# Clustered attention and two MLPs on one core: the attention rewritten with the values stationary in two column halves

## The chip, the cores and the metric

The kernel runs on one core of a Trainium2 chip. Its time is device microseconds of that core; a run is one execution of the whole program. A profile is one execution taken by the hardware profiler, with a span from the first to the last instruction.

## The reference

Batch 2, 8 heads, sequence 768, head size 64, 16 clusters; all in float32.

```python
q_assign = np.argmax(np.einsum('bhsd,hcd->bhsc', q_n, c_n), axis=-1)
k_assign = np.argmax(np.einsum('bhsd,hcd->bhsc', k_n, c_n), axis=-1)
mask = q_assign[:, :, :, None] == k_assign[:, :, None, :]
scores = np.where(mask, scale * np.matmul(q, k.transpose(0, 1, 3, 2)), -1000000000.0)
scores = scores - np.max(scores, axis=-1, keepdims=True)
attn = np.exp(scores)
attn = attn / (np.sum(attn, axis=-1, keepdims=True) + 1e-09)
attn_out = np.matmul(attn, v)
...
g = xn @ w_gate                               # xn: RMS-normalised rows, 1536 x 512
x = (g * sigmoid(g) * (xn @ w_val)) @ w_out   # d_ff 1536
h = x @ w_in                                  # d_ff 2048
out = (s * relu(h) ** 2 + b) @ w_out2
```

Query and key attend to each other only if the same centroid is nearest to both. A query whose cluster has no key gets the mean of all values.

## The kernel before

**Layout.** There are 16 heads (batch times heads). Scores stand transposed in PSUM: 128 keys down, 384 queries across, so a head has 12 units u, six key tiles kt for each half e of the queries. Values are split into a rounded high part and a rest, so that a score is the sum of two fp32r products of 384 columns (L908, L909): q and k rounded with sixteen one-hot rows, a penalty row for each cluster and the row of maxima (`qx`, `kx`), and the rests against the rounded parts (`qy`, `ky`).

**One head on TensorE (`main`, L895).** For each unit: one or two maxima products of the *next* head (`maxima`, L884, placed by `MAX_UNITS`), two score products, an extra (cluster product of the head after next, L868; sum of values, L876; turn of the maxima, L880), and the weighted sum of the unit three units back (`pv`, L836). There p is stationary, 128x128 three times, and the values move, 64 columns with a column of ones in front for the denominator; in plain f32 each product is two records, so a unit has six (L845). At the end of each half three fallback products (L852) add the mean of the values for queries without keys.

**The other engines.** ScalarE takes exp of each unit (L480) into one of six buffers and rounds q and k (L464, L466). VectorE reduces each maxima product (L631), works out the nearest clusters (L641 to L691, with two subtractions on POOL, L390 and L396), the fallback (L662 to L676) and the final division (`finish`, L616 to L620) into `x_all`, rows of tokens. POOL makes the rests of q and k (L409, L411). SP issues all transfers in program order; the transposed one-hot and penalty rows go from `rows_t` to four DMAs (L300), the row of maxima by one (L306).

**Order.** All engines walk the same list of heads, written out by hand with semaphores; `PE_AT`, `ACT_AT`, `DVE_AT` and `MAX_SLOTS` say at which unit an extra stands. Heads 4 to 11 are a hardware loop of four, the others are written out. An engine works its list strictly in order, and a wait holds up all that is behind it.

**The MLPs.** Tokens go in three groups of 512. At L926 a group's normalised rows are transposed on TensorE (sixteen records, L930), rounded and split (L511, L743). Then 12 steps of the first and 16 of the second MLP follow, each a set of fp32r products of 512 columns (L963 to L1003), with each weight tile split into a high part (ScalarE) and a rest (VectorE).

## Time and profile before

| | |
|---|---|
| median of 3 runs | 907.37 us (904.29 to 911.59) |
| profiled execution, span | 914.6 us |
| TensorE busy | 869.6 us (95%) |
| VectorE, ScalarE, POOL busy | 584.1, 325.4, 85.3 us |
| chain that ended last | TensorE 88%, VectorE 5%, issue 5% |
| first score product | 35.8 us |
| first MLP product | 347.2 us |
| mean granted TensorE clock | 0.959 of full speed |

The granted clock is the clock that TensorE was given, as a share of 2.4 GHz; 0.50 is 1.2 GHz. A start in a row is in us from the start of the span, and in square brackets behind a row stands the idle time of the engine before it and what ended it. TensorE's ends are modelled, so starts are the safer reading. The profiled execution is 7.2 us longer than the median of the runs; differences are laid on the median.

### The profile page before, as it was taken

To read this page: it belongs to the slowest core of one execution; us is meant where nothing else is said; L and a number is where in the kernel's file an instruction comes from. 1 tells how busy PE (TensorE), PEld (TensorE's weight loads), DVE (VectorE), ACT (ScalarE), POOL (GpSimd) and SP (SyncE) were. 2 spreads that over 40 slices of the span, in tenths; PEclk is the share of its full clock that TensorE was granted. 3 is DMA by queue.
4 is the path that set the end of the run, shared out by engine and by line. 5 is a ranking of instruction groups with operands and counts; after the bars stand their busy time and mean duration, and the time that the engine had idled before them with its cause. 6 is when DMAs were issued, how large, how long until landed. Compare 5 with 4: busy or idle time off the path is not lost.

```text
span 914.6 us, 14656 instructions
## 1 busy us (share of the span) xinstructions
PE 869.6 (95%) x4497; PEld 746.6 (82%) x4497; DVE 584.1 (64%) x1150; ACT 325.4 (36%) x576; POOL 85.3 (9%) x97
## 2 busy tenths in 40 slices
PE   1799999989999999999999999999999999999997
PEld 0589889879899897888788888887888888878886
DVE  5865665766878766544676665555866654557664
ACT  2233333443544455222333342223433332233332
POOL 5322222222322200000000000000000000000000
PEclk9986776997999999999999999999999999999999
DMA  5643333453454221232222343222223333222221
GB/s 132 157 93 78 80 79 79 85 116 78 87 104 88 52 79 45 94 103 80 70 93 93 121 155 113 82 79 69 92 100 111 136 125 103 92 67 95 92 92 57
DMA packets 72951, 85.58 MB, mean 94 GB/s; under 512 B 43632, under 2 KB 43728, under 8 KB 72912
## 3 DMA queue, kind: packets, MB, share of 16 engines
q1 hardware_dynamic: 72912, 85.13, 33.3%
q8 instruction: 17, 0.28, 0.1%
q14 instruction: 22, 0.18, 0.1%
HBM read 69.27 MB, written 3.15 MB: 79 GB/s over the span
## 4 chain that ended last, share of the span: by engine, by line
PE 88%; DVE 5%; issue 5%; ACT 0%; DVEq 0%; POOL 0%; DMA 0%; SPq 0%; ACTq 0%; POOLq 0%
PE psum L845 13%; PE psum L963 7%; PE psum L969 7%; PE psum L964 7%; PE psum L893 5%; PE psum L981 5%; PE psum L998 5%; PE psum L982 5%; PE psum L987 5%; PE psum L999 5%; PE psum L1003 5%; PE psum L908 4%; PE psum L909 4%; PE psum L942 3%; PE psum L947 3%
## 5 line engine op out<-in xcount | busy, mean ns | idle before, releaser
L845 PEld LDWEIGHTS psum<-v_rows,p_all 128*128 128x128 f32 x1152 | 172.8, 213 | 5.6 <-issue 3.7
L845 PE MATMUL psum<-v_rows,p_all 128*128 128x65 f32 x1152 | 168.9, 288 | 0.0
L480 ACT ACTIVATE p_all<-psum 128x384 f32<-128x384 f32 x192 | 93.8, 488 | 183.7 <-PE psum L909 182.2
L631 DVE TENSOR_REDUCE m_half<-psum 128x1 f32<-128x384 f32 x192 | 100.7, 552 | 61.9 <-PE psum L893 56.5
L963 PE MATMUL psum<-qkx,wi_hi 128*128 128x512 f32 x288 | 112.5, 391 | 0.0
L964 PE MATMUL psum<-qkx,wi_lo 128*128 128x512 f32 x288 | 112.1, 389 | 0.0
L763 DVE TENSOR_TENSOR raw_a<-gated,psum 128x512 f32<-128x512 f32 x36 | 24.8, 688 | 124.5 <-ACT gated L520 124.5
L893 PE MATMUL psum<-qkx 128*128 128x384 f32 x192 | 77.4, 461 | 26.9 <-DVE m_half L631 17.3
L451 ACT ACTIVATE wo_hi<-wo_raw 128x512 fp32r<-128x512 f32 x84 | 53.1, 632 | 107.2 <-PE psum L1003 67.4
L789 DVE TENSOR_TENSOR raw_a<-gated 128x512 f32<-128x512 f32 x48 | 33.2, 692 | 71.6 <-ACT gated L542 71.6
L908 PE MATMUL psum<-qkx 128*128 128x384 f32 x192 | 78.9, 411 | 0.0
L520 ACT ACTIVATE gated<-psum 128x512 f32<-128x512 f32 x36 | 21.6, 600 | 159.3 <-PE psum L969 159.3
L594 DVE TENSOR_TENSOR wi_lo<-wi_raw,wi_hi 128x512 fp32r<-128x512 f32 (+1 forms) x84 | 76.7, 914 | 2.1 <-ACT wi_hi L444 2.1
L969 PE MATMUL psum<-qkx,wi_hi 128*128 128x512 f32 x288 | 77.0, 389 | 0.0
L981 PE MATMUL psum<-y_hi,wi_hi 128*128 128x512 f32 x192 | 75.4, 393 | 0.3
L998 PE MATMUL psum<-wo_hi,h_hi 128*128 128x512 f32 x192 | 75.1, 391 | 0.0
L982 PE MATMUL psum<-y_hi,wi_lo 128*128 128x512 f32 x192 | 74.8, 390 | 0.0
L999 PE MATMUL psum<-wo_lo,h_hi 128*128 128x512 f32 x192 | 74.8, 389 | 0.0
L909 PE MATMUL psum<-qy,ky 128*128 128x384 f32 x192 | 71.0, 370 | 0.0
L893 PEld LDWEIGHTS psum<-qkx 128*128 128x128 f32 x192 | 38.1, 224 | 37.4 <-DVE m_half L631 27.0
L444 ACT ACTIVATE wi_hi<-wi_raw 128x512 fp32r<-128x512 f32 (+1 forms) x84 | 67.8, 807 | 2.1 <-DMA wi_raw<-w_dram 2.0
L963 PEld LDWEIGHTS psum<-qkx,wi_hi 128*128 128x128 f32 x288 | 54.1, 188 | 12.1 <-ACT qkx L511 1.0
(113 smaller groups left out, 1385.0 us busy)
## 6 DMA issues: line engine op xcount, KB each, us to landing
wo_raw<-w_dram SPq DMA_DIRECT2D x84, 256.0 KB, 3.1
wi_raw<-w_dram SPq DMA_DIRECT2D x36, 512.0 KB, 3.6
wi_raw<-w_dram SPq DMA_DIRECT2D x48, 256.0 KB, 2.7
raw_a<-qk_dram SPq DMA_DIRECT2D x16, 384.0 KB, 4.7
raw_qk<-q_k_dram SPq DMA_DIRECT2D x16, 384.0 KB, 4.5
v_rows<-v_dram SPq DMA_DIRECT2D x16, 192.0 KB, 4.5
qkx<-rows_t SPq DMA_DIRECT2D x64, 48.0 KB, 2.1
qy<-qkx SPq DMA_DIRECT2D x16, 192.0 KB, 2.5
```

Source lines behind the costliest of these rows:

```text
L631: d.tensor_reduce(m_half[:, t // 2, t % 2:t % 2 + 1], ps_max[t % NM], AX.X, ALU.max).then_inc(max_taken, 1)
L845: last = t.matmul(ps_pv[e][:, j, 0:VW], p_all[u % NP_][:, q], v_rows[x][:, kt, :], start=(kt == 0 and j == 0), stop=False, skip_group_chec ...
L893: t.matmul(ps_max[w % NM], qx[(x + 1) % NX][:, P * j:P * j + P], kx[(x + 1) % NX][:, HALF * f:HALF * f + HALF], start=True, stop=True).the ...
L908: t.matmul(ps_scores[u % NS], kx[x][:, k], qx[x][:, q], start=True, stop=False)
L909: t.matmul(ps_scores[u % NS], ky[p][:, k], qy[p][:, q], start=False, stop=True).then_inc(scored, 1)
L963: t.matmul(bank, wi_hi[par][:, q], x_hi[:, c, :], start=(c == 0), stop=False)
L964: t.matmul(bank, wi_lo[par][:, q], x_hi[:, c, :], start=False, stop=False)
L969: last = t.matmul(bank, wi_hi[par][:, q], x_lo[:, c, :], start=False, stop=(c == DT - 1))
L981: t.matmul(psum[:, par, :], wi_hi[par][:, q], y_hi[:, c, :], start=(c == 0), stop=False)
L982: t.matmul(psum[:, par, :], wi_lo[par][:, q], y_hi[:, c, :], start=False, stop=False)
L998: t.matmul(psum[:, 4 + r, :], h_hi[par][:, q], wo_hi[par][:], start=first, stop=False)
L999: t.matmul(psum[:, 4 + r, :], h_hi[par][:, q], wo_lo[par][:], start=False, stop=False)
```

## The change

Only the attention and the way from it to the MLPs are new; the MLP products and their order are kept.

- **Weighted sums.** `pv(h, kt)` takes both halves of the queries at once. The values of a key tile (128x64) are stationary and p moves, 384 columns for each half; the half e = 0 goes to PSUM partitions 0 to 63, e = 1 to 64 to 127. The output of a head stays transposed and goes by two DMAs (`place_x`) into `x_t`, features down.
- **Denominators.** POOL adds the first five p tiles of a head (`add`, four a head, 128x768); TensorE multiplies ones (64 columns) with that sum and with the sixth tile (`denominators`); ScalarE copies the result with the epsilon added (`take_den`), VectorE takes the reciprocal of 128x384 and multiplies (`finish`).
- **Fallback** products, the sum of values and what prepares them are removed; so are the transposes ahead of the MLPs.
- **Maxima** are taken over 768 keys at once, in one pair of PSUM banks: six pairs of products and six reductions a head (`maxima`, `take_max`).
- **Clusters** are worked out for two heads at once: a cluster product at kt 4 of even heads, three operations of 128x384 on POOL, three activations on ScalarE, four operations on VectorE; the rows are placed by `place_first` (12 DMAs a pair) and `place_second` (4).
- PSUM bank 7 is shared by the denominators, the turned maxima and the cluster product.
- Group 0's squares, root and normalisation stand inside heads 10 to 14; those of groups 1 and 2 inside the MLPs, with four one-column products (`sum_squares`), four that widen the result (`widen_rr`), and POOL for squares and rests.
- All 16 heads and the three token groups are written out.

```diff
+            def place_first(G):
+                p = G % 2
+                wait(sp, scored, U * (2 * G - 2))
+                sp.wait_ge(cl_dve, 4 * G + 4)
+                for t, c in ((q1[p], 0), (k1[p], NCL)):
+                    for g in range(NG):
+                        sp.dma_start(t[D:D + NCL, :, TG * g:TG * g + TG].bitcast(F32),
+                                     rows_t[32 * g + c:32 * g + c + NCL]).then_inc(placed1[p], DMA)
+                sp.wait_ge(rounded, 2 * G + 2)
+                sp.dma_start(q1[p][0:D].bitcast(F32), hi[0:D].bitcast(F32)).then_inc(placed1[p], DMA)
+                sp.dma_start(k1[p][0:D].bitcast(F32), hi[D:P].bitcast(F32)).then_inc(placed1[p], DMA)
+                sp.dma_start(k1[p][KR - 1:KR].bitcast(F32), hi[P - 1:P].bitcast(F32)).then_inc(placed1[p], DMA)
+                sp.wait_ge(lowered, 2 * G + 2)
+                sp.dma_start(q1[p][KR - 1:KR].bitcast(F32), lo[D - 1:D].bitcast(F32)).then_inc(placed1[p], DMA)
...
+            def place_m(h):
+                sp.wait_ge(m_copied, h + 1)
+                sp.dma_start(q2[h // 2 % 2][D - 1:D, h % 2, :].bitcast(F32).rearrange("o (j r) -> o j r", r=P),
+                             m_row_t[0:KT, :]).then_inc(m_in[h % 2], DMA)
+            def place_x(h):
+                b, hh = divmod(h, H)
+                row = D * (hh % 2)
+                sp.wait_ge(x_set, h + 1)
+                for e in range(2):
+                    sp.dma_start(x_t[row:row + D, hh // 2, S * b + HALF * e:S * b + HALF * e + HALF],
+                                 x_h[h % 2][D * e:D * e + D, :]).then_inc(x_out[h % 2], DMA)
...
+            def add(h, i):
+                pool.wait_ge(exped, U * h + 2 * i + 2)
+                if i == 1:
+                    wait(pool, den_done, h - 1)
+                    first = p_of(h, 0)
+                else:
+                    pool.wait_ge(added, NADD * h + i - 1)
+                    first = acc[h % 2]
+                g.tensor_tensor(acc[h % 2][:], first[:], p_of(h, i)[:], ALU.add).then_inc(added, 1)
...
+            for h in range(FIRST, BH):
+                G = (h + 3) // 2
+                pairs = 0 <= G < NPAIR
+                if h % 2 == 1 and pairs:
+                    below_max(G)
+                if live(h):
+                    add(h, 1)
+                if h % 2 == 1 and pairs:
+                    ranked(G)
+                if h % 2 == 0 and pairs and h >= -2:
+                    rest(G, 0)
+                if live(h):
+                    add(h, 2)
+                if h % 2 == 0 and pairs and h >= -2:
+                    rest(G, 1)
+                if h % 2 == 1 and pairs:
+                    below_first(G)
+                if live(h):
+                    add(h, 3)
...
+                if live(h):
+                    add(h, 4)
...
+            def take_den(h):
+                act.wait_ge(den_done, h + 1)
+                wait(act, rden_set, h)
+                s.activation(den[:], psum[:, 7, 0:HALF], ACT.Identity, bias=eps_col[:, 0:1]).then_inc(den_taken, 1)
...
+                for kt in range(KT):
                     if live(h):
+                        exp(h, kt, 0)
+                    if kt == 4 and live(h - 1):
+                        take_den(h - 1)
+                    if live(h):
+                        exp(h, kt, 1)
+                    if pairs and kt == 1:
+                        sign_of_max(G)
+                    if pairs and kt in (3, 4):
+                        round_heads(G, kt - 3)
+                    if pairs and kt == 5:
+                        one_hot(G)
...
+            def take_max(h, w):
+                dve.wait_ge(max_scored, KT * h + w + 1)
+                d.tensor_reduce(m_row[:, w:w + 1], ps_max, AX.XY, ALU.max).then_inc(max_taken, 1)
...
+            def finish(h):
+                dve.wait_ge(den_taken, h + 1)
+                wait(dve, x_set, h)
+                d.reciprocal(rden[:], den[:]).then_inc(rden_set, 1)
+                dve.wait_ge(rden_set, h + 1)
+                wait(dve, x_out[h % 2], 2 * DMA * (h // 2))
+                d.tensor_tensor(x_h[h % 2][:], psum[:, 5 + h % 2, 0:HALF], rden[:], ALU.mult).then_inc(x_set, 1)
...
+            for h in range(FIRST, BH):
+                GE, GO = (h + 4) // 2, (h + 3) // 2
...
+                if live(h + 1):
+                    for w in range(KT):
+                        take_max(h + 1, w)
...
+                if odd:
+                    first_max(GO)
+                if live(h + 1):
+                    copy_m(h + 1)
+                if even:
+                    cluster_max(GE)
...
+                if live(h - 1):
+                    finish(h - 1)
+                if odd:
+                    turn_rows(GO)
...
+            def scores(h, kt, e):
+                G, i, p = h // 2, h % 2, h // 2 % 2
+                n = U * h + 2 * kt + e
+                if kt == 0 and e == 0:
+                    pe.wait_ge(placed2[p], (G // 2 + 1) * N_P2)
+                    pe.wait_ge(m_in[i], (G + 1) * DMA)
+                wait(pe, exped, n - NS + 1)
+                k, q = slice(P * kt, P * kt + P), slice(HALF * e, HALF * e + HALF)
+                t.matmul(psum[:, n % NS, 0:HALF], k1[p][0:KR, i, k], q1[p][0:KR, i, q], start=True, stop=False)
+                t.matmul(psum[:, n % NS, 0:HALF], k2[p][:, i, k], q2[p][:, i, q], start=False, stop=True
+                         ).then_inc(scored, 1)
...
+            def maxima(h, w):
+                G, i, p = h // 2, h % 2, h // 2 % 2
+                if w == 0:
+                    pe.wait_ge(placed1[p], (G // 2 + 1) * N_P1)
+                wait(pe, max_taken, KT * h + w)
+                for f in range(2):
+                    last = t.matmul(ps_max[:, f, :], q1[p][0:KR, i, P * w:P * w + P],
+                                    k1[p][0:KR, i, HALF * f:HALF * f + HALF], start=True, stop=True)
+                last.then_inc(max_scored, 1)
+            def pv(h, kt):
+                G, i = h // 2, h % 2
                 if kt == 0:
+                    wait(pe, x_set, h - 1)
+                    pe.wait_ge(v_in[G % 2], (G // 2 + 1) * DMA)
+                pe.wait_ge(exped, U * h + 2 * kt + 2)
+                for e in range(2):
+                    last = t.matmul(psum[D * e:D * e + D, 5 + h % 2, 0:HALF], vv[G % 2][:, i, kt, :],
+                                    p_of(h, kt)[:, HALF * e:HALF * e + HALF], start=(kt == 0), stop=(kt == KT - 1))
                 last.then_inc(pv_unit, 1)
+            def denominators(h):
+                wait(pe, m_copied, min(h + 2, BH))
+                if h % 2 == 0 and (h + 4) // 2 < NPAIR:
...
+                pe.wait_ge(added, NADD * (h + 1))
+                for src, first in ((acc[h % 2], True), (p_of(h, KT - 1), False)):
+                    for e in range(2):
+                        last = t.matmul(psum[D * e:D * e + D, 7, 0:HALF], ones[:, 0:D], src[:, HALF * e:HALF * e + HALF],
+                                        start=first, stop=not first)
+                last.then_inc(den_done, 1)
+            def turn_m(h):
+                pe.wait_ge(max_taken, KT * (h + 1))
+                if h == 0:
+                    pe.wait_ge(cl_dve, 5)
+                wait(pe, den_taken, h - 1)
+                t.transpose(ps_m, m_row[:], ident[:]).then_inc(m_turned, 1)
...
+            MAX_A, MAX_B = {0: 0, 1: 2, 3: 5}, {0: 1, 1: 3, 2: 4}
...
+            def slot(h, kt):
+                if live(h):
+                    scores(h, kt, 0)
+                if kt == 4 and live(h + 1):
+                    turn_m(h + 1)
+                if live(h + 1) and kt in MAX_A:
+                    maxima(h + 1, MAX_A[kt])
+                if live(h):
+                    scores(h, kt, 1)
+                hp, kp = divmod(KT * h + kt - LAG, KT)
+                if live(hp):
+                    pv(hp, kp)
+                if kt == 3 and live(h - 1):
+                    denominators(h - 1)
+                if kt == 4 and h % 2 == 0 and (h + 4) // 2 < NPAIR:
+                    cluster((h + 4) // 2)
+                if live(h + 1) and kt in MAX_B:
+                    maxima(h + 1, MAX_B[kt])
...
+            for h in range(FIRST, BH):
+                for kt in range(KT):
+                    slot(h, kt)
+            for kt in range(KT - LAG, KT):
```

## Rows read from the trace of the kernel before

**Rows 1.** windows view: busy us (count) per engine, granted clock, DMA share, GB/s.

```profile
60.70:84.40 23.70, 23.68 (x100) 22.47 (x100) 10.48 (x28) 5.57 (x12) 3.81 (x4) 0.50 0.31 66
...
217.70:302.90 85.20, 81.61 (x615) 75.78 (x614) 68.97 (x178) 41.32 (x83) 23.39 (x20) 1.00 0.44 90
...
303.10:306.30 3.20, 3.20 (x15) 3.20 (x13) 1.95 (x5) 0.49 (x1) 0.00 (x0) 0.50 0.67 125
```

**Rows 2.** TensorE in order of time, one head: start, us, engine, line, operation.

```profile
169.06 0.50 PE L852 MATMUL psum<-fallback,qkx 128*128 128x66 f32 x3
...
184.10 0.34 PE L909 MATMUL psum<-qy,ky 128*128 128x384 f32 x1
...
184.27 0.78 PE L845 MATMUL psum<-v_rows,p_all 128*128 128x65 f32 x6
...
184.86 0.60 PE L893 MATMUL psum<-qkx 128*128 128x384 f32 x2
...
186.23 0.50 PE L852 MATMUL psum<-fallback,qkx 128*128 128x66 f32 x3
```

**Rows 3.** TensorE around one cluster product, and the tile view of that product.

```profile
180.04 0.33 PE L909 MATMUL psum<-qy,ky 128*128 128x384 f32 x1
...
180.30 0.53 PE L868 MATMUL psum<-raw_a,cen_head 128*32 128x192 f32 x8
...
180.76 0.88 PE L845 MATMUL psum<-v_rows,p_all 128*128 128x65 f32 x6
...
L868 PE MATMUL psum<-raw_a,cen_head x8: 326/338/350, 180.3 to 180.5; 128*32 128x192 f32 x8
```

**Rows 4.** all engines in order of time, a product and its readers.

```profile
171.64 0.34 PE L909 MATMUL psum<-qy,ky 128*128 128x384 f32 x1
...
172.09 0.49 ACT L480 ACTIVATE p_all<-psum 128x384 f32<-128x384 f32 x1 [0.54 <-PE psum L909]
...
172.37 0.55 DVE L631 TENSOR_REDUCE m_half<-psum 128x1 f32<-128x384 f32 x1
...
172.97 0.44 PE L893 MATMUL psum<-qkx 128*128 128x384 f32 x1 [0.15 <-DVE m_half L631]
```

**Rows 5.** groups by line and shape: busy us, mean ns, idle before.

```profile
L631 DVE TENSOR_REDUCE m_half<-psum 128x1 f32<-128x384 f32 x192 | 100.7, 552 | 61.9 <-PE psum L893 56.5 <-issue 4.8
...
L641 DVE STREAM_TRANSPOSE cl_t<-psum 128x192 f32<-128x192 f32 x16 | 6.1, 382 | 3.1 <-PE psum L868 2.7
...
L618 DVE RECIPROCAL rden<-den 128x3 f32<-128x3 f32 x32 | 5.6, 176 | 1.1
...
L729 DVE RECIPROCAL rrms<-rms 128x6 f32<-128x6 f32 x1 | 0.2, 192 | 2.9 <-ACT rms L493 2.9
...
L588 DVE RECIPROCAL cen_n<-cen_n 128x1 f32<-128x1 f32 x1 | 0.2, 163 | 0.0
...
L409 POOL TENSOR_TENSOR k_lo<-raw_qk,qkx 64x768 f32<-64x768 f32 x16 | 29.6, 1847 | 15.9 <-PE psum L909 14.6 <-issue 0.7 <-POOL cl_d L396 0.5
```

**Rows 6.** in order of time: late one-hot, two of five idle pieces.

```profile
100.50 1.55 DVE L682 TENSOR_SCALAR q_hot<-cl_d 128x192 f32<-128x192 f32 x1
...
59.07 0.44 PE L893 MATMUL psum<-qkx 128*128 128x384 f32 x1 [1.65 <-DVE m_half L631]
...
301.00 0.44 PE L893 MATMUL psum<-qkx 128*128 128x384 f32 x1 [1.65 <-DVE m_half L631]
```

**Rows 7.** in order of time: the start of the attention and its end.

```profile
16.71 2.73 SPq L300 DMA_DIRECT2D qkx<-rows_t  x4
...
20.93 0.69 PE L893 MATMUL psum<-qkx 128*128 128x384 f32 x1 [9.02 <-DMA qkx<-rows_t]
...
35.77 0.69 PE L908 MATMUL psum<-qkx 128*128 128x384 f32 x1
...
345.28 1.94 PE L930 MATMUL psum<-ident,xn 128*128 128x128 f32 x16 [1.19 <-DVE xn L736]
...
347.18 0.50 PE L963 MATMUL psum<-qkx,wi_hi 128*128 128x512 f32 x1
```

More of the change, by code:

```diff
@@ L125, in attention_and_mlps @@
[L125 to L135 removed]
+        ps_max = psum[:, 3:5, 0:HALF]
@@ L150, in attention_and_mlps @@
+        exped, pv_unit, added, den_done, den_taken = (sem(n) for n in (
+            "exped", "pv_unit", "added", "den_done", "den_taken"))
+        rden_set, x_set = sem("rden_set"), sem("x_set")
         G_TOK = 4 * P
@@ L342, in group @@
                 store(g)
-            groups(sp, group)
-            sp.wait_ge(stored, 1 + NG_TOK * 4 * DMA)
+            for g in range(NG_TOK):
+                group(g)
+            sp.wait_ge(stored, NG_TOK * 4 * DMA)
         @block.gpsimd
@@ L416, in _, with by_side @@
-            heads(pool, main)
+            g.memset(ones[:], 1.0).then_inc(const, 1)
+            for c in range(NCL):
+                last = g.memset(ramp[:, c:c + 1], float(NCL - c) / 32.0)
+            last.then_inc(const, 1)
+            g.memset(eps_col[:], EPS_SUM).then_inc(const, 1)
+            g.memset(big_col[:], BIG).then_inc(const, 1)
+            pool.wait_ge(const, N_CONST)
+            wide = [P, 4 * JT, NCL]
+            def by_side(t):
+                return t[:].rearrange("p h j (s c) -> p (h j s) c", c=NCL)
@@ L550, in pair2 @@
                             round_wo(g + 1, 0, 0)
-                for j in range(2):
+                for j in range(4):
                     pair2(j)
-                    if more(g):
-                        round_x(g + 1, j)
-                with act.Fori(2, F2 // 2 - 1) as j:
+                    if more(g) and j == 0:
+                        root(g + 1)
+                    if more(g) and j in (2, 3):
+                        for c in range(2 * j - 4, 2 * j - 2):
+                            round_x(g + 1, c)
+                with act.Fori(4, F2 // 2 - 1) as j:
                     pair2(j)
@@ L560, in group_act @@
                 for r in (0, 2):
-                    act.wait_ge(stored, 1 + g * 4 * DMA)
+                    wait(act, stored, g * 4 * DMA)
                     s.activation(o_sb[r], psum[:, 4 + r, :], ACT.Copy).then_inc(o_act, 1)
-            for half in range(2):
-                round_x(0, half)
-            squares()
-            groups(act, group_act)
+            for g in range(NG_TOK):
+                group_act(g)
         @block.vector
@@ L917, in _ @@
[L917 to L931 removed]
+            def scores(h, kt, e):
+                G, i, p = h // 2, h % 2, h // 2 % 2
+                n = U * h + 2 * kt + e
+                if kt == 0 and e == 0:
[6 more added lines that the diff above has]
+                         ).then_inc(scored, 1)
@@ new lines, in sum_squares, with widen_rr @@
+            def sum_squares(gr, bank):
+                pe.wait_ge(sq_pool, sq_steps(gr))
+                for j in range(4):
+                    last = t.matmul(psum[:, bank, j:j + 1], sq[0][:, P * j:P * j + P], ones[:, 0:1], start=True,
+                                    stop=True)
+                last.then_inc(summed, 1)
+            def widen_rr(gr, bank):
+                pe.wait_ge(rr_set, gr + 1)
+                for j in range(4):
+                    last = t.matmul(psum[:, bank, P * j:P * j + P], rr[:, j:j + 1].broadcast_to([P, P]), ident[:],
+                                    start=True, stop=True)
+                last.then_inc(rr_wide, 1)
```

894 lines of the change are left out of this document (354 added, 540 removed).

## Prediction

> **What bounds the kernel now.** I read the granted clock by stretch first, then TensorE's order of time inside one head, then the idle pieces of TensorE with their releasers, then the prices of the other engines' instructions. From 360 us on TensorE is busy without a break and at full clock, and the change leaves those products as they are: the question lies in the attention, from the first score at 35.8 us to the first product of the MLPs at 347.2 us [rows 7], 311 us for 16 heads. In an undisturbed head one fallback group follows the next but one after 17.2 us [rows 2]; TensorE is the limit, and one unit's six weighted-sum records take 0.59 us beside 0.34 us for its two score products. Only part of the heads run so. Five stretches, 75 us together, ran at the lower clock of 1.2 GHz (first and last of the five, with an undisturbed stretch at 2.4 GHz, in [rows 1]). Before each fall TensorE had stood idle for 1.65 us or more in one piece, behind a maximum on VectorE (five such pieces, first and last in [rows 6]); the 1.19 us before the transposes [rows 7] were followed by no fall. What made VectorE late is seen in [rows 6]: the one-hot line took 1.55 us where a subtraction on POOL ran beside it.
>
> **What the new PE order costs, at full clock.** A product of 384 columns is 0.17 us behind another [rows 2]; a score half S or a maximum M (two products) is 0.345.
> - The weighted sums (12 x 0.59 = 7.1 us a head) and two fallback groups (about 0.35 each) go. In their place come six calls pv, each with two 64-column halves. That halves run side by side is seen in the cluster product, which uses four column groups: its eight records, two passes of 192 columns, all begin within 0.2 us, and the next product comes 0.46 us after the first; but the array is entered 0.26 us after the product before it instead of 0.17 [rows 3]. So 0.09 to enter, 0.46 - 0.09 = 0.37 for two passes of 192, hence about 0.70 for two of 384, and about 0.2 to drain and to load the next weights unhidden: 1.0 us a call. Ends: 0.55 (384 columns a pass at 0.17) and 1.6 (halves one after the other). I take 1.0, scaled from the nearest row. Six make 6.0 us.
> - Denominators (ones times the Pool's sum and times the last p): four such passes, 1.4 us (0.7 to 2.8 by the same ends).
> - Scores 12 x 0.345 = 4.1, maxima 6 x 0.345 = 2.1, turn 0.15, as before; the cluster product of two heads, 0.8, falls into even heads.
> Work: 13.75 us in an odd head, 14.55 in an even one.
>
> **The waits it adds.** From a product's start to its reader's start is 0.45 us, and from a maximum's end to TensorE 0.05 [rows 4].
> - The maxima share one pair of banks. A reduction of 384 takes 0.55 us, of 768 then about 0.95 (0.40 more, 1 ns an element). From one M to the next: 0.17 + 0.45 + 0.95 + 0.05 = 1.62 us. Where only S stands between (second to third maximum, fifth to sixth), 0.69 us are covered and TensorE waits 0.93. Twice a head: 1.9 us.
> - turn_m(h+1) at kt 4 waits for den_taken, and ScalarE takes that behind exp(h, 4, 0), whose score was issued just ahead: 0.45 + 0.49 + about 0.5 + 0.05 - 0.17 = 1.3 us a head. Behind it stand the second half of the scores, pv and the cluster product.
> Even head 17.8 us, odd 16.95 us.
> - VectorE comes late to the next head. After the cluster product of an even head, which ends 2.0 us before the head does, it does: start 0.35, transpose of 384 about 0.58 (0.38 for 192), reduction 0.55, reciprocal of 384, product 0.55, with 0.25 between them. The reciprocal is the one unseen price: 128x3 takes 176 ns and 128x1, 128x6 are nearly the same [rows 5], so the rows bound it by the 0.55 us of a reduction below and, at 176/3 ns an element, far above. The slope is nearer than either end: 6 more or fewer elements move it by about 28 ns, say 5.6 ns each (192 ns less 163 ns over five), 2.3 us. So VectorE is free 4.6 - 2.0 = 2.6 us into the odd head, its first maximum is done at 3.55, and the second M, due at 1.93 (two S, one M, one pv), waits 1.6 us. At the other end (0.55 us) this wait is gone. From odd to even, without cluster work ahead of it, 0.2 us.
> A pair: 17.8 + 0.2 + 16.95 + 1.6 = 36.5 us, 18.3 a head: more than the 17.2 of an undisturbed head now.
>
> The Trainium skill has a price for the same thing: VectorE: DVE Perf Modes, section First, the fixed hardware budget, says that reciprocal is an iterative divide with a repeat count of 8. At the 0.96 GHz of that page's table this is, as an estimate, 3.2 us for 384 elements; the sum below would come out 11 us later by it.
>
> **What hides the rest.** POOL gets four adds of 128x768 a head: 1.85 us each as for 64x768 [rows 5], with three cluster steps (half of that for 384 elements) and two subtractions a pair 10.6 us a head, under 18: covered, and denominators are read only at kt 3 of the next head. No SBUF-to-SBUF scalar operation of VectorE is left beside it, so the 1.55 us case of [rows 6] goes. ScalarE: 12 x 0.49 plus about 2.2, 8 us a head, covered but for the wait above. SP: place_first issues 12 DMAs a pair at 0.68 us (four take 2.73, [rows 7]), place_second 4, all ahead of place_m; the row of maxima is copied about 3.2 us before the head ends, and with 0.7 to issue and 1.5 to land (20.93 less 16.71 and 2.73, [rows 7]) this cover is thin, about 1 us.
>
> **Ends of the stage.** The first maximum came 4.2 us after the first of four row DMAs [rows 7]; now 12 stand there: 8 x 0.68 = 5.4 us later, the rest of the start about as long: first score at 41 instead of 35.8. Heads 0 to 11 are six pairs, 219 us; heads 12 to 14 without cluster work 17 each, 51; the last, without maxima, 11.5 and two calls pv of 1.0; 3 us for group 0's squares and normalisation, now inside heads 10 to 14. In all 286.5: the MLPs begin at 327.5. The idle 1.19 and the 1.9 us of transposes ahead of the MLPs [rows 7] are gone in this. Denominators and reciprocal of head 15 stand behind the first step: +2. Against 347.2 this is -18 us, if the clock holds.
>
> **The clock.** The wait of 1.6 us at the start of each odd head, with 0.93 more just behind it, is the kind of idle piece that all five falls followed. I take one fall a pair, six, each 15 us long as the mean of the five. At 1.2 GHz all products double: 28 us for a head (25.5 of work, 2.5 of waits left), so 15 us cost 15 x (1 - 18.3/28) = 5.2 us, six 31. Sum: -18 + 31 = +13 us. The profiled span is 914.6, the median 907.4; laid on the median: 920 us.
>
> **Rivals.**
> - **The clock holds** (not slower). If the waits stay at 1.2 us or under, as when the reciprocal is under 1.9 us, no stretch falls: 907 - 18 = 889; with the late wait gone too, another 11 less, 878. For: idle of 1.19 us did nothing. Against: 1.6 is nearer to 1.65, and the next wait follows at once.
> - **VectorE is the bound**: reciprocal dearer, 3.2 us. Late waits 2.5 and 1.1 us, 11 us in six pairs, and falls certain: 931; with stretches as long as the longest now, 24 us, 950.
> - **The halves do not overlap**: pv 1.6, denominators 2.8, +5 us a head, of which waits absorb perhaps one: 907 - 18 + 64 = 953 without any fall, more with. It decides from a call of about 1.25 us up. Against: [rows 3].
> - **Shorter waits everywhere**, PE work alone: pv at 0.55 would take 43 us off; waits are then longer, so I give it little: 850 to 865.
>
> **Numbers.** Chances: forecast 0.46 (a quarter of it with few or short falls, within 1%), clock holds 0.38 (a fifth of it within 1%), VectorE 0.06, no overlap 0.06, shorter waits 0.04. About 1%, 9 us, is what a measurement of this kernel can tell. Faster: 0.31 + 0.04, and 0.01 of the forecast's low end: 0.36. Same: 0.12 + 0.07 = 0.19. Slower: 0.45. Range 868 (half way between 878 and the shortest) to 960 (both bad cases' lower part); forecast alone 905 to 940.
>
> **What would show it.** pv's records pairwise together and about 1.0 us from S to the next M; two idle pieces of 0.9 us a head behind maxima, one of 1.3 before the turn, released by ScalarE; RECIPROCAL near 2.3 us; the second maximum of odd heads released by VectorE; clock falls behind it. Records of pv one after the other, a fed TensorE at 14 us a head, or a row of maxima that lands late would make the prediction wrong.

## The result and the profile after

The changed kernel takes 943.7 us (median of four runs, 939.0 to 947.6) beside 909.5 us for the kernel before in the same session: ratio 1.042 [1.035, 1.048], slower. The ratio is of the fast executions; a slow one of the kernel before (918.6 us) is not in it. The forecast was 920, in a range of 868 to 960; 943.7 lies inside that range, but above the 905 to 940 given for the forecast alone. Its working was laid against the profiled spans, 914.6 before and 945.8 after, so the two are compared there (us; the forecast's terms are those of the prediction):

| stretch | before | forecast | after |
|---|---|---|---|
| first score product | 35.8 | 41 | 42.3 |
| heads 0 to 11 | | 219 + 31 = 250 | 248.0 |
| heads 12 to 14 | | 51 | 60.1 |
| head 15 to the first MLP product | | 16.5 | 14.8 |
| first MLP product at | 347.2 | 358.5 | 365.2 |
| from there to the end | 567.4 | 569.4 | 580.6 |
| span | 914.6 | 928 | 945.8 |

Two stretches went wrong, heads 12 to 14 (+9) and the MLPs (+11). The rest of the miss against the medians, 5 us, is that the profiled run of before stood 7 us above its median and that of after 2.

TensorE of the kernel after in order of time, the four places of heads where the table is cut, and the first product of the MLPs:

```profile
42.34 0.66 PE L780 MATMUL psum<-q,k 81*128 81x384 f32 x1 [2.30 <-DMA q<-m_row_t]
...
290.34 0.42 PE L780 MATMUL psum<-q,k 81*128 81x384 f32 x1
...
350.40 0.45 PE L780 MATMUL psum<-q,k 81*128 81x384 f32 x1
...
365.19 0.50 PE L923 MATMUL psum<-x_hi,q 128*128 128x512 f32 x1
```

Next TensorE inside head 2 and at the start of head 3, where the prediction's prices and waits can be read:

```profile
86.41 0.62 PE L790 MATMUL psum<-k,q 81*128 81x384 f32 x2
86.86 0.34 PE L780 MATMUL psum<-q,k 81*128 81x384 f32 x1
87.04 0.34 PE L781 MATMUL psum<-q,k 128*128 128x384 f32 x1
...
93.40 0.34 PE L781 MATMUL psum<-q,k 128*128 128x384 f32 x1
94.89 0.27 PE L826 MATMUL psum<-ident,m_row 128*32 128x128 f32 x1 [1.14 <-ACT den L432]
...
97.66 0.34 PE L781 MATMUL psum<-q,k 128*128 128x384 f32 x1
97.93 0.87 PE L801 MATMUL psum<-p_all,vv 128*64 128x384 f32 x4
98.72 0.44 PE L780 MATMUL psum<-q,k 81*128 81x384 f32 x1
...
102.30 0.73 PE L790 MATMUL psum<-k,q 81*128 81x384 f32 x2 [1.46 <-DVE m_row L599]
```

A pv call (L801, four records) stands between a score product at 97.66 and the next at 98.72. Less the 0.17 us by which one product of 384 columns follows another, it costs 0.89 us. The tile view of this one call shows its records beginning two by two, a pair at 97.9 and a pair at 98.3:

```profile
L801 PE MATMUL psum<-p_all,vv x2: 537/537/537, 97.9 to 97.9; 128*64 128x384 f32 x2
L801 PE MATMUL psum<-p_all,vv x2: 486/486/486, 98.3 to 98.3; 128*64 128x384 f32 x2
```

Each turning of the maxima (L826) waits 1.14 us for ScalarE's copy of the denominators (4.65 us once, in head 5), and the second maximum of head 3 waits 1.46 us for VectorE. VectorE in the same stretch says why:

```profile
97.15 0.58 DVE L617 STREAM_TRANSPOSE cl_t<-psum 128x384 f32<-128x384 f32 x1 [1.68 <-PE psum L836]
97.77 0.55 DVE L619 TENSOR_REDUCE cl_max<-cl_t 128x24 f32<-128x384 f32 x1
98.24 2.54 DVE L609 RECIPROCAL rden<-den 128x384 f32<-128x384 f32 x1
100.82 0.56 DVE L612 TENSOR_TENSOR x_h<-psum,rden 128x384 f32<-128x384 f32 x1
101.30 0.95 DVE L599 TENSOR_REDUCE m_row<-psum 128x1 f32<-128x768 f32 x1
```

ScalarE had copied the denominators by 94.7, but the reciprocal stood behind the cluster maxima, which waited for the cluster product. The first maximum of head 3 was taken only at 101.3. Behind this wait the clock fell. The windows view (busy us and count per engine, granted clock, DMA share, GB/s) has it beside an undisturbed stretch, and the MLPs:

```profile
62.00:102.60 40.60, 33.93 (x182) 18.05 (x175) 22.14 (x25) 16.82 (x35) 21.65 (x15) 1.00 0.34 87
102.60:116.30 13.70, 12.88 (x36) 7.12 (x36) 5.25 (x6) 3.52 (x8) 5.46 (x5) 0.50 0.70 185
...
365.20:940.00 574.80, 569.05 (x2488) 461.63 (x2487) 352.81 (x534) 180.42 (x281) 30.10 (x22) 1.00 0.28 95
```

There were six such stretches ahead of the MLPs, 78.7 us together: from 102.6, 188.0, 228.9 and 269.9, each 13.7 us and each behind a wait of 1.45 to 1.46 us like the one shown; from 157.3 behind a wait of 4.65 us that a transfer caused; and from 327.9 (17.1 us) behind one of 1.35 us in head 14. Before, it was 75 us in five [rows 1, 6]. The waits of 2.74 and 2.72 us in the MLPs were followed by no fall here.

### The profile page after: what moved, and what is told of

Read it like the earlier page. It is cut to its first block, busy times and chain, and to the rows that moved or that the text cites. A ratio compares the mean times of both kernels' runs of the same rounds, so it can differ in the third digit from the quotient of the medians.

```text
span 945.8 us, 11283 instructions
## 1 busy us (share of the span) xinstructions
PE 853.1 (90%) x3729; PEld 610.8 (65%) x3729; DVE 521.0 (55%) x726; ACT 314.7 (33%) x550; POOL 206.1 (22%) x158
## 4 chain that ended last, share of the span: by engine, by line
PE 81%; DVE 10%; ACT 2%; issue 2%; DMA 2%; SPq 1%; POOL 0%; DVEq 0%; ACTq 0%; POOLq 0%
PE psum L801 7%; PE psum L923 7%; PE psum L929 7%; PE psum L924 7%; PE psum L790 6%; PE psum L941 4%; DVE m_row L599 4%; PE psum L956 4%; PE psum L942 4%; PE psum L957 4%; PE psum L947 4%; PE psum L961 4%; PE psum L902 3%; PE psum L903 3%; PE psum L907 3%; PE psum L780 3%
## 5 line engine op out<-in xcount | busy, mean ns | idle before, releaser
L599 DVE TENSOR_REDUCE m_row<-psum 128x1 f32<-128x768 f32 x96 | 91.7, 955 | 105.5 <-PE psum L790 105.5
L923 PE MATMUL psum<-x_hi,q 128*128 128x512 f32 x288 | 114.1, 396 | 2.7 <-DVE k L647 2.7
L924 PE MATMUL psum<-x_hi,k 128*128 128x512 f32 x288 | 114.1, 396 | 0.0
L790 PE MATMUL psum<-k,q 81*128 81x384 f32 x192 | 70.4, 454 | 48.2 <-DVE m_row L599 31.4
L801 PE MATMUL psum<-p_all,vv 128*64 128x384 f32 x384 | 96.8, 589 | 0.0
L339 POOL TENSOR_TENSOR acc<-acc,p_all 128x768 f32<-128x768 f32 x48 | 88.0, 1834 | 37.7 <-ACT p_all L426 37.4
L780 PE MATMUL psum<-q,k 81*128 81x384 f32 x192 | 79.6, 415 | 5.5 <-ACT p_all L426 3.1
L647 DVE TENSOR_TENSOR k<-raw,q 128x512 fp32r<-128x512 f32 (+1 forms) x84 | 78.6, 936 | 8.6 <-ACT q L477 8.6
L929 PE MATMUL psum<-x_lo,q 128*128 128x512 f32 x288 | 78.8, 396 | 0.0
L523 ACT ACTIVATE p_all<-psum 128x512 f32<-128x512 f32 x36 | 21.6, 600 | 159.9 <-PE psum L929 159.9
L781 PE MATMUL psum<-q,k 128*128 128x384 f32 x192 | 72.5, 377 | 0.0
L780 PEld LDWEIGHTS psum<-q,k 81*128 81x128 f32 x192 | 41.5, 216 | 35.8 <-issue 22.5
```

The source lines that it names most:

```text
L339: g.tensor_tensor(acc[h % 2][:], first[:], p_of(h, i)[:], ALU.add).then_inc(added, 1)
L599: d.tensor_reduce(m_row[:, w:w + 1], ps_max, AX.XY, ALU.max).then_inc(max_taken, 1)
L647: d.tensor_tensor(wi_lo[par][:, 0:cols], wi_raw[par][:, 0:cols], wi_hi[par][:, 0:cols].bitcast(F32), ALU.subtract).then_inc(wi_rest, 1)
L780: t.matmul(psum[:, n % NS, 0:HALF], k1[p][0:KR, i, k], q1[p][0:KR, i, q], start=True, stop=False)
L781: t.matmul(psum[:, n % NS, 0:HALF], k2[p][:, i, k], q2[p][:, i, q], start=False, stop=True).then_inc(scored, 1)
L790: last = t.matmul(ps_max[:, f, :], q1[p][0:KR, i, P * w:P * w + P], k1[p][0:KR, i, HALF * f:HALF * f + HALF], start=True, stop=True)
```

## The experiments

The first theory: **the six falls of the clock come from the one late maximum of the odd heads**, and what remains is in the MLPs. The rivals: the falls come from the many short waits, or from this load as such; or VectorE is the bound and any wait taken away comes back.

**1. VectorE finishes a head first.** Of the VectorE loop:

```
                if live(h - 1):
                    finish(h - 1)
+               if even:
+                   cluster_max(GE)
```

(and the same two lines gone from ahead of it).

> Edit: in even heads VectorE divides the head before last (reciprocal 2.54 us and product 0.56 us) ahead of the cluster maxima (0.58 + 0.55 us) instead of behind them. Theory 1 (the six falls of the granted clock come from the 1.46 us in which TensorE waits for the second maximum of an odd head, because the reciprocal starts only at 98.24 behind the cluster maxima): the reciprocal starts near 95.5, the second maximum no longer waits, at most one or two stretches at 0.5 are left (the one behind the late DMA of head 6 among them), first MLP product near 328, whole time 899 to 912 us. Rival A (the falls come from the many short waits of every head, 1.14 us ahead of the turned maxima and twice 0.70, not from this one): the 1.46 us go, the falls stay, 930 to 940 us. Rival B (the wait only changes place, the cluster maxima now being late for the first maxima of the odd head): 940 to 948 us.

Measured: 926.6 us, ratio to before 1.021 [1.014, 1.028], first MLP product at 348.2. The 1.46 us are gone in every odd head, and five stretches at 0.5 are left ahead of the MLPs, 41 us together (two more, of 3.4 us each, stand at the MLPs' waits of 2.74 and 2.71 us). Four of the five stand at another wait, in odd heads 3, 5, 7 and 9: TensorE, then ScalarE, in order of time:

```profile
114.29 0.27 PE L826 MATMUL psum<-ident,m_row 128*32 128x128 f32 x1 [3.19 <-ACT den L432]
...
112.45 0.84 ACT L440 ACTIVATE hi<-raw 128x768 fp32r<-128x768 f32 x1 [3.47 <-DMA k<-lo]
113.20 0.47 ACT L426 ACTIVATE p_all<-psum 128x384 f32<-128x384 f32 x1
113.57 0.57 ACT L432 ACTIVATE den<-psum,eps_col 128x384 f32<-128x384 f32 x1
```

ScalarE's rounding of the next pair (L440) overwrites the tile that a transfer of the last pair still reads. With shorter heads it comes too early, and the denominators stand behind it. In the kernel after the same had happened once, as the 4.65 us wait. None of the three times held: the late maximum was gone, and most of the falls stood at another wait.

**2. The turned maxima in another bank.**

```
-        ps_m = psum[0:32, 7, 0:P]
+        ps_m = [psum[0:32, 5 + i, 512 - P:512] for i in range(2)]
...
-                wait(pe, den_taken, h - 1)
+                wait(pe, m_copied, h)
```

> Edit: the turned maxima go to columns 384 to 511 of the two banks of the head sums instead of the bank of the denominators, so that the transpose no longer waits until ScalarE has taken the denominators (the bank of the denominators gets waits of its own in the denominators and the cluster product). The order on VectorE stays that of the kernel after. Theory 1: the 1.14 us ahead of the transpose go in all 16 heads, everything in a head moves up by as much, the 1.46 us and the falls stay: 924 to 932 us. Rival A (falls from the short waits of every head): the falls become fewer as well, 890 to 915 us. Rival C (the 1.14 us are given back, since VectorE, not this wait, sets the length of a head): 938 to 946 us.

Measured: 938.6 us, ratio 1.034 [1.023, 1.045]. That is rival C's time, but not for its reason: undisturbed odd heads fell from 16.9 to 15.6 us, so VectorE did not set their length, but eleven stretches at 0.5 ahead of the first MLP product took more than half of it back (first product at 357.1 instead of 365.2). Theory 1 had expected the falls to stay as they were; with the wait gone there were more.

**3. Both.**

> Edit: both of these edits. Theory 1: neither the 1.14 us nor the 1.46 us, at most two falls, first MLP product near 312, 880 to 895 us, below the kernel before. Rival A: like one of the two alone, whichever removes the falls, 885 to 915 us. Rival B or C: above 920 us.

Measured: 939.0 us, ratio 1.036 [1.025, 1.047], first MLP product at 349.2, eight falls ahead of it; theory 1's 880 to 895 is excluded. ScalarE waits here too for the transfer (3.41 us at 110.74), the reciprocal behind it starts at 112.47, and the second maximum waits 1.51 us at 117.00.

**4. The place of x.**

```
+        gap = sb("gap", [P, 8])
         x_hi, x_lo = sb("x_hi", ...
```

> Edit: 32 unused bytes ahead of the two tiles of rounded and remaining x, so that these start at byte 32 of a 64-byte line as the weights' tiles do, instead of at byte 0; nothing else. Theory P (the steps of 232 and 235 ns between the in1 products, where before had 227, come from where the moving tile lies against the weights' tile): steps of 227 in all four groups, first MLP product unmoved at 365, whole time 5 to 8 us less, 935 to 939 us. Rival Q (they come from other engines' traffic or from the instruction stream): steps stay at 232 to 235 and the time at 941 to 947 us.

Measured: 939.6 us, ratio 1.033 [1.025, 1.042]; first MLP product at 365.8, MLPs 575.9 us instead of 580.6. The groups view (busy us, mean ns of one), first the kernel after:

```profile
L923 PE MATMUL psum<-x_hi,q 128*128 128x512 f32 x288 | 114.1, 396 | 2.7 <-DVE k L647 2.7
L929 PE MATMUL psum<-x_lo,q 128*128 128x512 f32 x288 | 78.8, 396 | 0.0
```

and with 32 bytes put ahead of the tiles:

```profile
L924 PE MATMUL psum<-x_hi,q 128*128 128x512 f32 x288 | 112.4, 390 | 2.7 <-DVE k L648 2.7
L930 PE MATMUL psum<-x_lo,q 128*128 128x512 f32 x288 | 77.0, 389 | 0.0
```

From one start to the next the medians of these products, whose moving operand is x, were 232 to 235 ns, and are 227 here, as before. The products right behind them (L902, L903), whose own tiles did not move, had 230 to 232 and have 227 too; all others had 227 throughout. So the place of x is the cause, as theory P says, and the MLPs are 4.7 us shorter, though a fall of 3.4 us stood in them that the kernel after did not have; the whole time is just above theory P's 935 to 939. By the kernels' lists of tiles, counted from a multiple of 64 bytes, x starts at byte 0 in the kernel after and the weights at byte 32, in before both at byte 0; here both at byte 32.

**5. The rounding later as well.** Experiment 1, and on ScalarE:

```
-                    if pairs and kt in (3, 4):
-                        round_heads(G, kt - 3)
+                    if pairs and G and kt == 5:
+                        round_heads(G, 0)
+                    if h % 2 == 0 and 0 < (h + 2) // 2 < NPAIR and kt == 0:
+                        round_heads((h + 2) // 2, 1)
```

> Edit: VectorE finishes a head ahead of the cluster maxima (as in the first run), and ScalarE rounds the next pair's heads at the end of the odd head and in the first step of the even one, instead of in steps 3 and 4 of the odd head, where that first run had it waiting 3.4 us for the transfer of the rests to the operand tiles (and TensorE behind it). Theory 1, as the first run leaves it (a fall of the clock follows one wait of TensorE of more than about 1.3 us, whoever causes it: VectorE in the kernel after, ScalarE behind that transfer in the first run): at most three stretches at 0.5 ahead of the MLPs, those behind the waits of the last three heads, first MLP product 325 to 336, whole time 900 to 914 us. Rival A (the clock falls at this load whatever single waits there are): five or more stretches, 918 us or more. Rival D (the later rounding makes the pair's tiles late): new waits of TensorE for q and k, 925 us or more.

Measured: 912.1 us, ratio 1.006 [1.002, 1.010]; first MLP product at 329.0; no fall from 61 to 293 us, and two between that and the MLPs:

```profile
61.00:293.00 232.00, 196.90 (x1027) 105.43 (x1027) 132.15 (x146) 102.23 (x212) 137.85 (x88) 1.00 0.44 110
293.00:303.20 10.20, 9.79 (x27) 4.86 (x27) 2.87 (x3) 2.47 (x6) 2.93 (x3) 0.50 0.46 165
```

Theory 1 as this run has it (a fall follows one long wait, whoever causes it) holds for the kernel after, and rival A does not. TensorE is busy 85% of the long stretch, much as in the undisturbed part of the kernel after (84%), and each head still has its 1.14 us and twice 0.70 us; without the longer waits the clock stays up. The other executions agree: the mean granted clock of the whole program was 0.989 or more in all ten, 0.972 or less in the four of the kernel after. Heads 2 to 10 take 17.87 and 16.89 us. Of the 36 us by which the first MLP product comes earlier, odd heads 3, 7, 9 and 11 give 6.6 to 7.3 each and head 5, which had waited for the transfer, 7.3.

**6. This and the turned maxima.**

> Edit: as the run before, and the turned maxima in the banks of the head sums, so that the transpose does not wait for the denominators. Theory 1: heads of 15.6 and 17.0 us, two of the three waits of a head gone, first MLP product 306 to 320, 880 to 898 us. Rival A (falls from the two waits of 0.70 us that are left, or from the load): five or more stretches at 0.5, 900 to 920 us. Rival E (the transfers of a pair, some 4 MB in two heads, do not keep up with heads of 16.3 us): waits for DMA in the odd heads, 905 us or more.

Measured: 913.9 us, ratio 1.011 [1.007, 1.016]: the 1.14 us are gone in all heads and nothing is gained. The first MLP product stands at 331.6. Heads of 15.6, 16.1 and 17.0 us are there, but heads 2, 3, 4, 10 and 11 take 17.6 to 20.1, each with a fall. What precedes the first fall, at 83.2, is not one long wait:

```profile
81.15 0.62 PE L794 MATMUL psum<-k,q 81*128 81x384 f32 x2 [0.56 <-DVE m_row L603]
82.82 0.66 PE L794 MATMUL psum<-k,q 81*128 81x384 f32 x2 [0.71 <-DVE m_row L603]
```

The odd head is now so short that its reciprocal makes the next even head's second maximum late, by 0.56 us. This pair stands in five even heads. In heads 2, 4 and 10 a fall followed, in 6 and 8 none; the fall of head 3 at 103.7 had only a single wait of 0.69 us ahead of it. So it does not take one wait above 1.3 us, and theory 1 was too narrow there. Seven falls and 913.9 us are what rival A forecast; its reason, the two waits of 0.70 us or the load, is tested in experiment 9, which keeps both. TensorE waited nowhere in the heads for a transfer, so rival E is out.

**7. The MLPs' two waits.** Heads as in the kernel after; the gap of experiment 4; `place_x(BH - 1)` on SyncE behind the first four loads of weights; and on GpSimd:

```
                 pool.wait_ge(summed, gr)
+                wait(pool, outs_done, ST * (gr - 1) + 1 if gr > 1 else 0)
```

> Edit: heads as in the kernel after; in the MLPs 32 unused bytes ahead of the tiles of x (as in the fourth run), the last head's two stores of x behind the first four loads of weights in SyncE's order instead of ahead of them, and GpSimd's squares of the last token group one step of the next group's first MLP later instead of in the middle of the second MLP. Theory P: steps of 227 ns, neither the wait of 2.74 us near 381 nor that of 2.72 us near 527, MLPs of 563 to 566 us instead of 580.6, whole time 926 to 934 us. Rival Q (these waits have other causes and come back at the next step): MLPs of 569 to 577 us, 934 to 941 us.

Measured: 929.2 us, ratio 1.031 [1.022, 1.040]; MLPs 568.0 us, 12.6 less than in the kernel after, and near the 567.4 of before. (Its first MLP product came at 352.8: in this second execution of the heads of the kernel after, in one session with experiment 5, falls followed the late maxima of the same four heads and the transfer in head 5 again. In experiment 4, a third one, the late maximum of head 9 was followed by none.) What the two waits had been, in the kernel after: SyncE, TensorE, then VectorE and GpSimd.

```profile
365.31 12.17 SPq L213 DMA_DIRECT2D x_t<-x_h  x4
377.52 0.59 SPq L219 DMA_DIRECT2D raw<-w_dram  x1
...
383.92 0.49 PE L923 MATMUL psum<-x_hi,q 128*128 128x512 f32 x1 [2.74 <-DVE k L647]
...
530.18 0.49 PE L956 MATMUL psum<-q,k 128*128 128x512 f32 x1 [2.72 <-DVE k L692]
...
512.32 0.55 DVE L730 TENSOR_SCALAR h_all<-acc,sb_col 128x512 f32<-128x512 f32 x1
512.90 0.43 DVE L692 CAST k<-h_all 128x512 fp32r<-128x512 f32 x1
...
518.59 1.40 DVE L730 TENSOR_SCALAR h_all<-acc,sb_col 128x512 f32<-128x512 f32 x1
520.11 1.06 DVE L692 CAST q<-h_all 128x512 fp32r<-128x512 f32 x1
...
519.66 1.23 POOL L390 TENSOR_TENSOR sq<-x_t 128x512 f32<-128x512 f32 x1
```

SyncE's stores of x wait for head 15, so the loads of weights behind them went out at 377.5. And the squares of the last token group, which the change gave to GpSimd, ran from 519.7 to 529.8 in the second MLP, where VectorE was already busy 14.35 of 18 us (500 to 518): its line of 0.55 us took 1.40. Both waits are gone here and the steps are 227 ns, as theory P says; the MLPs took 2 us more than its 563 to 566.

**8. All of these,** and ScalarE's rounding of x in the last heads two to three steps later, with GpSimd's rests of x behind it.

> Edit: all of these, and ScalarE's rounding of x in the last heads two to three steps later (step 5 of heads 13 and 14, step 2 of heads 14 and 15), since it waited there for VectorE's products that come behind the maxima. Theory 1 and P: at most two stretches at 0.5 ahead of the MLPs, first MLP product 303 to 316, MLPs of 563 to 566, 866 to 884 us, below the kernel before by 3 per cent or more. Rivals A or E: 888 to 910 us.

Measured: 890.5 us, ratio 0.987 [0.977, 0.997]; first MLP product at 317.4, MLPs 568.2. Three falls are left in the heads (82.9, 185.3, 253.5). The forecast of 866 to 884 was missed, and the time is that of rivals A or E. The first two falls stand behind pairs of 0.56 and 0.70 us as in experiment 6, the third behind a wait of 1.02 us for GpSimd's squares.

**9. Denominators taken earlier.** On ScalarE `take_den(h - 1)` stands ahead of `exp(h, 4, 0)`.

> Edit: as the run before with all edits, and ScalarE takes the denominators ahead of the first exponential of step 4 instead of behind it. That run had heads of 16.1 and 17.0 us except four of 20 us; there TensorE waited 0.56 us and, 1 us later, 0.70 us for VectorE's maxima at the start of an even head, and a stretch at 0.5 followed. [...] Rival A (the falls have nothing to do with that pair of waits): three or more stretches, 886 to 895 us.

Measured: 877.3 us, ratio 0.972 [0.965, 0.979], below rival A's 886 to 895. The 0.56 us went, heads 1 to 10 take 15.6 and 16.6 us, first MLP product at 307.6; the one stretch at 0.5 (241.2, 17.1 us) stands behind a wait of 1.01 us for GpSimd's squares in head 11. The two waits of 0.70 us a head are still there and the clock stayed up for 188 us beside them, so rival A is out, here and for experiment 6.

**10. Maxima spread.** TensorE's order within a head:

```
-            MAX_A, MAX_B = {0: 0, 1: 2, 3: 5}, {0: 1, 1: 3, 2: 4}
+            MAX_AT = {0: 1, 1: 2, 2: 3, 3: 4}
...
+                if live(h + 1) and kt == 0:
+                    maxima(h + 1, 0)
```

with pv ahead of the scores in step 0, unit 5 behind the denominators and the turn behind pv of step 4; and `place_second` on SyncE right behind `place_m` of the even head.

> Edit: as the run before, and TensorE's order within a head is changed so that at least 1.3 us of other products lie between any two maxima units (unit 0 ahead of everything in step 0, units 1 to 4 at the ends of steps 0 to 3, unit 5 behind the denominators, the turning of the maxima at the end of step 4), and SyncE copies the second operand tiles of a pair a head's end earlier, ahead of the stores of x. Theory 1: the two waits of 0.70 us go as well, no stretch at 0.5 in the heads, heads of 14.3 and 15.1 us, first MLP product 281 to 292, 850 to 866 us. Rival F (the turned maxima then reach the operand tiles too late for the next head's first product, by up to 1 us): heads of 15 to 16 us, 866 to 880 us. Rival E (the transfers of a pair do not keep up): waits for DMA of more than 1 us in the heads and falls of the clock behind them, above 880 us.

Measured: 865.0 us, ratio 0.960 [0.953, 0.967]; first MLP product at 293.4. Odd heads take 14.84 us and even ones, with the cluster product, 16.15; in both the second maximum still waits for VectorE, 0.64 and 0.99 us, and so they are longer than theory 1's 14.3 and 15.1. GpSimd's squares held TensorE for 3.70 us in head 11, with a fall of 6.8 us that began in it.

**11. The best version.** As 10, with the cluster maxima of VectorE behind the odd head's first maximum, and GpSimd's squares in head 11 ahead of `below_first`.

> Edit: as the run before (maxima spread), and VectorE takes the cluster maxima behind the first maximum of the odd head instead of ahead of it, and GpSimd adds the squares of x while it waits in head 11, instead of ahead of the last add (where the run before left TensorE waiting 3.70 us for them, with the one stretch at 0.5 of its heads behind it). Theory 1: the waits of 0.64 to 1.05 us at the second maximum of odd heads go, no stretch at 0.5 ahead of the end, first MLP product 278 to 286, 848 to 858 us. Rival F (the turned maxima or the cluster rows are then late): 858 to 868 us.

Measured (six runs): 854.1 us, ratio to before **0.943 [0.939, 0.948]**; against the kernel after some 90 us. First MLP product at 288.3, MLPs 568.1.

```profile
59.00:236.00 177.00, 169.87 (x903) 92.19 (x902) 113.06 (x129) 88.81 (x188) 118.61 (x77) 1.00 0.53 129
236.20:239.60 3.40, 3.40 (x11) 1.78 (x11) 0.96 (x1) 0.98 (x2) 3.40 (x3) 0.51 0.76 163
288.30:852.00 563.70, 562.67 (x2490) 461.93 (x2488) 352.78 (x535) 180.87 (x283) 31.44 (x23) 1.00 0.30 97
```

TensorE is now busy 96% of the attention stretch and 99.8% of the MLPs. The 0.64 us of the odd heads went (13.95 us a head); the 0.99 us of the even heads stayed. The time is as forecast, though one fall is left, behind a wait of 1.48 us for ScalarE in head 12, and the first MLP product came 2 us later than forecast.

**12. The late maximum put back.** Kernel 11 with three reciprocals of ones on VectorE behind the first maximum of odd heads.

> Edit: that kernel with 2.5 us of useless VectorE work (three reciprocals of ones, 128x128, into a spare tile) behind the first maximum of the seven odd heads 1 to 13, so that TensorE waits there once, about 1.6 us by the run before, as it did in the kernel after; nothing else changes. Theory 1: a stretch at 0.5 begins behind nearly every one of these waits (five to seven), and a head with one is 1.6 us plus about 4 to 6 us longer: 35 to 55 us more than without. Rival A (the clock does not follow the wait): no or one such stretch, the waits alone, 8 to 14 us more. Rival G (the wait is made up for by slack elsewhere): 0 to 6 us more.

Measured: 882.7 us, ratio 0.978 [0.971, 0.985], 28.6 us more than without (21.5 between the two profiled executions). That lies between rival A's 8 to 14 and theory 1's 35 to 55. The new waits are 1.88 us once, 2.08 us five times and 1.08 us in head 13, 13.4 us together. Behind four of the seven the clock fell. Two of these waits:

```profile
95.83 0.62 PE L805 MATMUL psum<-k,q 81*128 81x384 f32 x2 [2.08 <-DVE m_row L609]
...
131.34 0.62 PE L805 MATMUL psum<-k,q 81*128 81x384 f32 x2 [2.08 <-DVE m_row L609]
```

and the windows behind 131.34 and behind 95.83:

```profile
131.40:138.40 7.00, 7.00 (x35) 4.11 (x36) 3.19 (x4) 2.32 (x5) 2.28 (x2) 1.00 0.68 185
...
96.60:103.40 6.80, 6.80 (x20) 3.32 (x18) 1.80 (x2) 1.96 (x4) 1.81 (x1) 0.50 0.58 162
```

Against kernel 11 head 5, without a fall, is 2.15 us longer, the wait alone; heads 3, 7 and 9, with one, are 5.2, 6.8 and 5.2 us longer. So a late maximum by itself does bring falls, against rivals A and G, and a fall of 6.8 to 10.2 us costs 3 to 5 us beyond the wait. But falls were fewer than theory 1 expected: behind the same 2.08 us at 131.34 the clock stayed up. What decides between two equal waits is open; no run here settles it, and the late maximum of head 9, followed by a fall in experiment 7 and by none in experiment 4, shows that the same wait in the same heads can go either way.

## Why the forecast was right, and where it fell short

The direction and the mechanism were right: slower, by the reciprocal that makes the odd heads' maximum late and by the clock that falls behind it. The size was not: 13 us more was forecast, about 34 were measured.

- **TensorE's prices** held for what is new. pv 0.89 us (forecast 1.0): the two halves do run side by side, as [rows 3] suggested, since their records begin in pairs. Denominators from 91.73 to 93.12 us, 1.39 (1.4). Undisturbed heads 17.9 and 16.9 us (17.8 and 16.95), but that close a match is luck: in head 2 the scores and maxima took 8.3 us where 6.2 was written (a pair of maxima 0.45 instead of 0.345, from 86.41 to 86.86, and products beside those of another kind 0.26 to 0.34 instead of 0.17), the six pv, from their own starts, 4.7 instead of 6.0, and the waits 2.7 instead of 3.2.
- **The waits it adds** held in kind and nearly in size: between maxima 0.70 twice a head (0.93), the turn 1.14 (1.3), the late maximum of odd heads 1.46 (1.6). Its due time was added up too low, 1.93 for the 2.04 that its own prices give; that leaves the 1.6 as it is.
- **The reciprocal**, the one unseen price, was 2.54 us (2.3 by the slope of [rows 5]). The Trainium skill (VectorE: DVE Perf Modes, First, the fixed hardware budget), with its repeat count of 8, gave an estimate of 3.2; the measurement lies between the two and decides.
- **The clock** held: a fall a pair was forecast, at 5.2 us each, and odd heads with one took 23.5 to 24.5 us where 16.95 + 1.6 + 5.2 = 23.8 was forecast. Experiments 5 and 12 show the cause. Parts of it were luck. A stretch was 13.7 us long instead of 15 and cost 5.2 to 5.8 us; the forecast had made it too cheap, since its 25.5 us of work at 1.2 GHz is less than twice 13.75 to 14.55, which would have given 6.1 us for 15. Head 5's fall was not behind its late maximum (the 1.45 us at 143.70 were followed by none) but behind the transfer; and head 1 had neither late maximum nor fall, which makes up for head 0, of 21.6 us, that ran at the low clock nearly throughout: its maxima took 1.01 us a pair instead of 0.62, until 61.7.

```profile
52.82 1.01 PE L790 MATMUL psum<-k,q 81*128 81x384 f32 x2
```

- **"The change leaves those products as they are"** failed. The products are the same, but the tile of x moved (4.7 us), and the work around them moved too: SyncE's last stores ahead of the weights, GpSimd's squares beside VectorE. Together 13.2 us where +2 was written; experiments 4 and 7 take 12.6 of it back.
- **Heads 12 to 14 at 17 each** failed, by 9 us: normalisation was counted as 3 us of work, without its waits. ScalarE's rounding of x waited 3.29 us for VectorE's product, and the exponentials stood behind it:

```profile
326.46 0.63 ACT L472 ACTIVATE x_hi<-xn 128x512 fp32r<-128x512 f32 x1 [3.29 <-DVE xn L642]
327.53 0.45 PE L780 MATMUL psum<-q,k 81*128 81x384 f32 x1 [1.35 <-ACT p_all L426]
```

  with the longest fall, 17.1 us, behind it.
- **The rival "the clock holds"** gave 878 us with the late wait gone too, or 885 as a span. Experiment 5 is that case up to head 11, and its span is 911.0. The MLPs (13 us more than forecast), heads 12 to 14 (57.4 instead of 51), head 0 and the start (5) make nearly all of the difference.
- **No overlap** (953) and **VectorE is the bound** (931 to 950) came nearer to the time than the forecast, for wrong reasons. The pv rows exclude the first. Against the second stand the reciprocal, 2.54 us instead of 3.2, the late maxima, 1.46 and none instead of 2.5 and 1.1, and experiment 5, where none was left.

## What to carry to other kernels

Before a rewritten stage is given its price by its work, lay out when each engine's in-order queue reaches the instruction that others wait for: here the 36 us that experiment 5 took back were a reciprocal behind a reduction and a rounding that waited for a transfer, not the products. A wait taken away need not pay: in experiments 2 and 6 the falls behind the waits that were left took more than half of it back, so look again at the order after each one. And a stage whose code is not touched still has to be checked for what moved around it: tile addresses, queue order, and the work that a neighbour engine now does beside it.

## What the runs showed of the hardware

- **The start of the moving tile** changed the step of 128x512 products: 232 to 235 ns with x at byte 0 and the weights at byte 32 behind a multiple of 64, 227 with both at 32 or both at 0. The Trainium skill (SBUF — State Buffer, SBUF: two separate sides) has TensorE's reads free of any contention. Experiment 4 does not say what the 5 to 8 ns are, and other offsets were not tried.
- **GpSimd beside VectorE**: while GpSimd worked through 128x512 tiles without a pause, VectorE's cast went from 0.43 to 1.06 us, its scalar line from 0.55 to 1.40. That agrees with the same section of the Trainium skill, by which, of the engines, these two alone share a pair of ports.
- **The clock** fell from 2.4 to 1.2 GHz at waits of 1.0 to 5.6 us, behind two of 0.56 and 0.71 us close together and, in experiment 6, behind one of 0.69. It stayed up for 232 us with waits of 1.14 and 0.70, and stayed up behind single waits of 1.45, 1.88, 2.08 and 2.74 us too. Once it had first risen, no kernel here was without a fall; the best one has one of 3.4 us ahead of the MLPs.
